# Half-swaps of x issued earlier, and the output transposes of the second MLP moved into a projection

**Profiler page.** The page is one execution under the profiler, slowest core; times in us unless marked ns, Lnnn a source line. Parts: engine busy times, 40 slices in busy tenths (PEclk is TensorE's granted clock), DMA queues, the critical chain, the costliest instruction groups (busy, mean ns, idle before and its releaser), DMA issues.

```text
span 1234.2 us, 28442 instructions
## 1 busy us (share of the span) xinstructions
PE 1200.6 (97%) x10792; PEld 1039.5 (84%) x10792; DVE 907.6 (74%) x1393; ACT 743.2 (60%) x1262; POOL 367.5 (30%) x297
## 2 busy tenths in 40 slices
PE   4998999999999999999999999999999999999997
PEld 4777888888888888888888889999999989999986
DVE  8887888888888888888756666666666656666665
ACT  4454544445444454444558777777777777777775
POOL 5200000000000000000025555555555655555554
PEclk9899999999999999999999999999999999999999
DMA  9304211222111221121322212211221222012200
GB/s 224 92 26 122 83 58 51 57 83 83 57 51 57 83 83 57 51 57 51 105 76 78 65 52 64 64 45 32 64 64 51 64 64 63 20 58 64 64 1 27
DMA packets 29151, 80.52 MB, mean 65 GB/s; under 512 B 2500, under 2 KB 17474, under 8 KB 28992
## 3 DMA queue, kind: packets, MB, share of 16 engines
q1 hardware_dynamic: 29120, 80.08, 22.2%
HBM read 49.40 MB, written 18.87 MB: 55 GB/s over the span
## 4 chain that ended last, share of the span: by engine, by line
PE 46%; issue 26%; POOL 20%; DVE 4%; ACT 1%; SPq 1%; DMA 1%; POOLq 1%; DVEq 0%; ACTq 0%
PE up L858 29%; POOL gl L361 20%; PE acc L862 16%; SPq L233 1%; DMA xS<-xT 1%; DVE hid L679 1%; PE up L922 1%; DVE gl L695 0%; PE acc L1016 0%; POOLq L363 0%; ACT hid L444 0%; DVE xs L763 0%; DVE mixed L588 0%; POOL w1l L335 0%; DVE y_a L773 0%
## 5 line engine op out<-in xcount | busy, mean ns | idle before, releaser
L361 POOL TENSOR_TENSOR gl<-hid,gh 128x512 fp32r<-128x512 f32 x254 | 323.6, 1296 | 240.6 <-ACT gh L487 240.6
L719 DVE SCALAR_TENSOR_TENSOR tapw<-up,tapw 128x512 f32<-128x512 f32 x256 | 164.8, 686 | 105.5 <-ACT tapw L480 105.5
L858 PE MATMUL up<-xS,w1h 64*128 64x512 f32 x1152 | 237.6, 388 | 0.5 <-DVE mixed L588 0.5
L727 DVE TENSOR_TENSOR hid<-tapw,up 128x512 f32<-128x512 f32 x256 | 164.4, 684 | 86.1 <-ACT tapw L494 85.8
L444 ACT ACTIVATE hid<-up 128x512 f32<-128x512 f32 x192 | 115.0, 599 | 183.2 <-PE up L858 183.2
L480 ACT ACTIVATE tapw<-up 128x512 int32<-128x512 f32 x256 | 139.3, 596 | 135.3 <-PE up L858 135.2
L457 ACT ACTIVATE gh<-hid 128x512 fp32r<-128x512 f32 x192 | 121.5, 633 | 136.9 <-DVE hid L679 136.3
L858 PE MATMUL up<-xT,w1h 64*128 64x512 f32 x1152 | 195.5, 390 | 4.7 <-DVE hid L679 3.7
L862 PE MATMUL acc<-gh,wo 64*128 64x512 f32 x1152 | 196.7, 392 | 2.6 <-DVE y_a L631 2.6
L679 DVE TENSOR_TENSOR hid<-hid,up 128x512 f32<-128x512 f32 x192 | 131.5, 685 | 77.3 <-ACT hid L444 76.3
L354 POOL TENSOR_TENSOR w2l<-raw,w2h 128x384 fp32r<-128x384 f32 x8 | 8.1, 1016 | 573.6 <-ACT w2h L384 573.6
(11 more groups left out here) (99 smaller groups left out, 2015.4 us busy)
## 6 DMA issues: line engine op xcount, KB each, us to landing
xs<-in_x_dram SPq DMA_DIRECT2D x14, 960.0 KB
first_mlp_out<-outs SPq DMA_DIRECT2D x16, 768.0 KB, 3.3
xT<-first_mlp_out SPq DMA_DIRECT2D x16, 768.0 KB, 4.8
xS<-first_mlp_out SPq DMA_DIRECT2D x32, 384.0 KB, 6.7
xS<-xT SPq DMA_DIRECT2D x30, 384.0 KB, 4.9
out_dram<-outs SPq DMA_DIRECT2D x16, 384.0 KB, 2.6
raw<-in_moe_w_in_dram SPq DMA_DIRECT2D x16, 96.0 KB, 2.6
xs<-in_moe_w_out_dram SPq DMA_DIRECT2D x1, 1536.0 KB, 7.6
```

Source lines behind the costliest of these rows:

```text
L361: nc.gpsimd.tensor_tensor(gl[:, r, :], hid[:, r, :], gh[:, r, :], ALU.subtract).then_inc(lo2, 1)
L719: nc.vector.scalar_tensor_tensor(fracs[:, r % 2, h, :], two(up, r)[:, h, :], QUARTER, turns[:, h, :], op0=ALU.add, op1=ALU.subtract).then_ ...
L727: nc.vector.tensor_tensor(two(hid, r)[:, h, :], fracs[:, r % 2, h, :], two(up, r)[:, h, :], ALU.mult).then_inc(prod2_done, 1)
L858: return nc.tensor.matmul(up[:, bank, :], w[low][rows, k, cols], x_part[rows, u, part, :], start=n == 0, stop=n == PASSES - 1)
```

**Timings so far.**

- time, median of 3: 1233.12 us (1232.67 to 1233.47)
- the profiled execution: its time: 1236.14 us
- its span: 1234.2 us
- TensorE matmul busy: 1200.6 us, 97%
- VectorE busy: 907.6 us, 74%
- ScalarE busy: 743.2 us, 60%
- GpSimd busy: 367.5 us, 30%
- mean granted TensorE clock: 0.993

**Reference program.**

```python
def _moe_ref(x, w_gate, w_val, w_out):
    gate = 1.0 / (1.0 + np.exp(-(x @ w_gate)))
    val = x @ w_val
    return (gate * val @ w_out).astype(np.float32)

def _moe2_ref(x, w_in, w_out):
    h = x @ w_in
    g = h * np.cos(h)
    return (g @ w_out).astype(np.float32)

def reference(...):
    attn_out = _attn_ref(x, weight_gen)     # (2, 4096, 192)
    x = attn_out.reshape(8192, 192)
    x = _moe_ref(x=x, **moe_kwargs)
    return _moe2_ref(x=x, **moe2_kwargs)
```

**Patch.** It has three parts. In the first MLP the swapped copies of the next tile are issued ahead of the load of x, and the 16 loads of the second MLP's weights move behind the second turn's swap and load of x. In the second MLP the transposes move from after the third down projection to after the third of its five pairs, with their wait ahead of that pair; ScalarE copies the transposed output out in two instructions, the low part first, and the sums wait for one or both. At the end, ScalarE makes the high parts of the last two steps half by half, and GpSimd and VectorE share the low parts.

```diff
-            def turn(t, parity):
+            def turn(t, parity, behind_swap=None):
+                swap_halves(t + 1, parity)
                 sp.wait_ge(att, (t + 2) * ATT_OPS)
                 load_x(t + 3, parity)
-                swap_halves(t + 1, parity)
+                if behind_swap:
+                    behind_swap()
                 store_y1(t)
             turn(0, 1)
             sp.wait_ge(w1_lo, F1)
             sp.wait_ge(wo1_lo, 2 * F1 // CH)
-            load_w2()
-            turn(1, 0)
+            turn(1, 0, behind_swap=load_w2)
...
+                sp.wait_ge(turned_top, t * 2 + 3)
                 sp.wait_ge(y2_ready, t + 2)
                 sp.dma_start(out_v[t], ysum[:, :, 0:D]).then_inc(y_stored, 16)
...
-            for r in range(RING - 2):
-                split_hidden(TILES * F2 // RING - 1, r)
+            pool.wait_ge(last_hi, 1)
+            nc.gpsimd.tensor_tensor(gl[:, 0, :], hid[:, 0, :], gh[:, 0, :], ALU.subtract).then_inc(lo2, 1)
...
-                nc.scalar.activation(ysum.rearrange("p j (q d) -> p j q d", d=DB)[:, :, 0:4:3, :],
-                                     up[:, 0, :].rearrange("p (j q d) -> p j q d", j=TJ, q=2),
-                                     ACT.Copy).then_inc(turned_top, 1)
+                turned_bank = up[:, 0, :].rearrange("p (j q d) -> p j q d", j=TJ, q=2)
+                nc.scalar.activation(ysum[:, :, D:], turned_bank[:, :, 1, :], ACT.Copy).then_inc(turned_top, 1)
+                nc.scalar.activation(ysum[:, :, 0:DB], turned_bank[:, :, 0, :], ACT.Copy).then_inc(turned_top, 1)
...
+            def segment2_last(t):                     # ScalarE
+                j = t * TWOS + TWOS - 1
+                for r in range(AHEAD + 2, TWOS - 1):
+                    step2(t, r)
+                last_hi_of(j - 1, TWOS - 2)
+                turns_of(j, TWOS - 1)
+                cos_of(j, TWOS - 1)
+                last_hi_of(j, TWOS - 1)
+                output2_copy(t)
+                output2_top(t)
...
-                dve.wait_ge(turned_top, t + 1)
+                dve.wait_ge(turned_top, t * 2 + 2)
...
+            def last_lo_of(n):                        # VectorE
+                dve.wait_ge(last_hi, n - (F2 - 5))
+                nc.vector.tensor_tensor(gl[:, n % RING, :], hid[:, n % RING, :], gh[:, n % RING, :],
+                                        ALU.subtract).then_inc(last_lo, 1)
+            def segment2_last(t):                     # VectorE
+                for r in range(AHEAD + 2, TWOS - 1):
+                    step2(t, r)
+                last_lo_of(F2 - 3)
+                step2(t, TWOS - 1)
+                last_lo_of(F2 - 2)
+                last_lo_of(F2 - 1)
+                output2_sum(t)
+                output2_bottom(t)
...
                 down_half(bottom, 1, a_lo, h, False, False)
+                if ahead_of_last_a:
+                    ahead_of_last_a()
                 down_half(top, 0, a_hi, l, False, stop)
                 last_a = down_half(bottom, 1, a_hi, l, False, stop)
                 if stop:
                     last_a.then_inc(down_a_done, 1)
+                if between:
+                    between()
...
-                if ahead_of_last:
-                    ahead_of_last()
                 down_half(top, 2, b_both, l, False, stop)
...
                 if r == AHEAD + 2:
+                    pe.wait_ge(turned_top, t * 2 + 1)
                     pe.wait_ge(y2_ready, t + 1)
...
-                    down2(t + 1, 2, ahead_of_last=lambda: wait_turn_back(t, (t + 1) * TWOS + (AHEAD + 1), 4))
-                    turn_back(0)
-                    turn_back(1)
+                    down2(t + 1, 2, ahead_of_last_a=lambda: wait_turn_back(t, (t + 1) * TWOS + (AHEAD + 1), 4),
+                          between=turn_back_both)
                     down2(t + 1, 3)
```

More of the change, by code:

```diff
@@ L511, in last_hi_of, with segment2 @@
                     nc.scalar.activation(two(gh, r)[:, h, :], two(hid, r)[:, h, :], ACT.Copy).then_inc(last_hi, 1)
-            def segment2(t, last=False):
+            def segment2(t):
                 for r in range(AHEAD + 2, TWOS):
                     step2(t, r)
[L516 to L524, removed]
+                step2(t + 1, 0)
+                step2(t + 1, 1, ahead_of_cos=lambda: output2_copy(t))
+                step2(t + 1, 2)
+                step2(t + 1, 3, behind_turns=lambda: output2_top(t))
+            def segment2_last(t):
[8 more added lines that the diff above has]
+                output2_top(t)
             act.wait_ge(consts, 1)
@@ L572, in _ @@
                 segment2(t)
-            segment2(TILES - 1, last=True)
+            segment2_last(TILES - 1)
         @block.vector
@@ L739, in step2, with segment2 @@
                     at_end()
[L741 to L747, removed]
+            def last_lo_of(n):
+                dve.wait_ge(last_hi, n - (F2 - 5))
+                nc.vector.tensor_tensor(gl[:, n % RING, :], hid[:, n % RING, :], gh[:, n % RING, :],
+                                        ALU.subtract).then_inc(last_lo, 1)
+            def segment2(t):
                 for r in range(AHEAD + 2, TWOS):
                     step2(t, r)
[L750 to L758, removed]
+                step2(t + 1, 0)
+                step2(t + 1, 1, ahead_of_prod=lambda: output2_sum(t))
+                step2(t + 1, 2)
+                step2(t + 1, 3, ahead_of_prod=lambda: output2_bottom(t))
+            def segment2_last(t):
[7 more added lines that the diff above has]
+                output2_bottom(t)
             for t in range(2):
@@ L767, in _ @@
             nc.vector.memset(prob[:, 1, :], 0.0).then_inc(y2_ready, 1)
+            nc.vector.memset(prob[:, 2, :], 0.0).then_inc(turned_top, 1)
             nc.vector.memset(prob[:, 0, :], 0.0).then_inc(y_stored, 16)
@@ L862, in down_half, with down @@
                 return nc.tensor.matmul(acc[:, bank, :], lhs[rows, :], g[rows, :], start=start, stop=stop)
-            def down(tile, wo, r, start, stop, ahead_of_last=None):
+            def down(tile, wo, r, start, stop, ahead_of_last_a=None, between=None):
                 a_hi, b_both, a_lo = wo[:, 0:P], wo[:, P:2 * P], wo[:, 2 * P:]
@@ L892, in down1, with down2 @@
                 down(t, wo1[:, f, :], f % RING, f == 0, f == F1 - 1)
-            def down2(t, f, last=False, ahead_of_last=None):
-                if last and f >= F2 - 2:
-                    pe.wait_ge(last_lo, f - (F2 - 3))
+            def down2(t, f, last=False, ahead_of_last_a=None, between=None):
+                if last and f >= F2 - 3:
+                    pe.wait_ge(last_lo, f - (F2 - 4))
                 else:
@@ L901, in down2 @@
                     pe.wait_ge(wo2_lo, 2 * (f // CH + 1))
-                down(t + TILES, wo2_chunk(f // CH)[:, f % CH, :], f % RING, f == 0, f == F2 - 1, ahead_of_last)
+                down(t + TILES, wo2_chunk(f // CH)[:, f % CH, :], f % RING, f == 0, f == F2 - 1,
+                     ahead_of_last_a, between)
             def wait_turn_back(t, ups, quarters):
@@ L917, in turn_back, with turn_back_both @@
                     ins.then_inc(turned, 1)
+            def turn_back_both():
+                turn_back(0)
+                turn_back(1)
             def transpose_half(rows, bank, q, j):
```

**After the run.** New time over old: 0.9947, so faster.

The changed kernel takes 1226.8 us (median of 5, 1225.83 to 1227.41) against 1233.12 us (median of 5, 1232.67 to 1233.47): 6.3 us less, a ratio of 0.9947 with a 95% interval of 0.9933 to 0.9962, which is 4.7 to 8.3 us. That is inside the range, and 0.4 us from the forecast time.

What follows compares the result with a forecast made beforehand. TensorE was taken to set the time, its matmuls busy for 97% of the span, so only its waits could be won. 1233.1 - 4.7 (swap) - 1.2 (end) = 1227.2 us, range 1223.8 to 1229.6.

Steps and rivals of the forecast that it cites:

- 4.7 us for the earlier swap: First MLP, third tile: TensorE's 3.0 us wait for the swapped copy goes, plus 1.7 us of lost clock; together 4.7 us.
- 0 for the moved transposes: Second MLP: up projection's 2.5 us of waits (13 times) stay, since earlier transposes don't bring VectorE's last addition forward; nothing counted.
- 1.2 for the end: Last projections: TensorE's 1.2 us wait for GpSimd's low part goes, as halved high parts let low parts start earlier.
- with the swap first the copy lands before it is wanted: First MLP, third tile: swapped copy issued ahead of the weight loads should land in time, removing TensorE's 3.0 us wait.
- 1.7 of clock: Around the swapped-copy wait: 3.4 us at half speed, from 0.92 and 0.74 granted in two 5 us stretches, loses 1.7 us.
- runs through: Second MLP: VectorE reaches its copies after its subtraction ends at 919.06, then works unbroken to the addition's end at 919.89.
- the forecast's other case: Second MLP: the transposes' 2.5 us are won as well, giving 1224.7 us; no separate chance given.
- The forecast's way to slower: Second MLP: earlier wait for products and sums holds TensorE 0.6 us in 15 tiles, 9 us, 1236 us; slower given 0.04.
- VectorE's extra work gives back some 0.2 us: At the end: VectorE's added work costs some 0.2 us of the 1.2 us won from GpSimd's low part.
- the 0.2 us counted for it: At the end: the low part copied out first gains about as much as VectorE's extra work gives back, some 0.2 us.

**Why the time came out as forecast, and three terms did not.**

The sum was right by luck, through errors that cancel. The forecast was 1227.2 us and the kernel takes 1226.8, but its terms were 4.7 us for the earlier swap, 0 for the moved transposes and 1.2 for the end, and the traces show 3.4, 2.4 and 0.3.

**The main cause of the gain** is the order of SyncE's DMAs. In the kernel before, the swapped copy of the third tile stood behind the loads of the second MLP's weights, and TensorE waited 3.0 us for it and then ran at the lower clock for some us. With the swap put first alone, the kernel took 1229.44 us instead of 1233.58, ratio 0.9972 (0.9960 to 0.9984), and the wait was gone. That is 3.4 of the 6.3 us, by the traces. The step that with the swap first the copy lands before it is wanted held.

**The size of that term was off.** It was taken as the wait of 3.0 us plus 1.7 of clock, 4.7 in all. Both went: every trace with the swap first grants full clock from 110 to 120 us, where the kernel before and the three kernels that kept the late swap show 0.83 to 0.87. But the tile became only 3.4 us shorter, 43.60 to 40.22 us between two sets of transposes. The failed step is to have priced a wait without asking which engine would be late next. ScalarE was: an exponential and two table loads, 4.2 us in one block, had begun under TensorE's wait. With the wait gone TensorE waits 0.74 us for VectorE's product, which waits for ScalarE's sigmoid, and 0.23 us for VectorE's sum soon after; with the slow restarts behind them these waits cost 1.5 us, and 1.3 of the 4.7 did not come. With the swap put first alone the same waits came, of 0.72 and 0.21 us. That ScalarE's block causes them is read from the traces; no kernel with that block elsewhere was run. The same kind of block stands one tile earlier in the changed kernel, at 70.88 to 74.92 us. ScalarE's copy of `y_a` comes only behind it, at 75.40, VectorE's sum at 76.14, and TensorE waits 2.65 us for the sum. The kernel before has that wait too: the change left it there, and it is longer than either of the new ones.

**The moved transposes were counted as nothing, and this step was wrong.** The prediction said that VectorE "runs through" from the end of its subtraction to the end of its addition, so that earlier transposes could not help. It does not run through: between its copy and its addition it waited for ScalarE's copy of the low part, which ended at 919.44, and the addition started at 919.47. The row of waits named VectorE as what TensorE waited for, the last link only. The two starts, 918.98 and 919.47, lie 0.49 us apart; without the wait they lie 0.33 apart. With the transposes moved and ScalarE's copy split, and nothing else changed, the kernel took 1231.63 us instead of 1233.58 (ratio 0.9979, 0.9964 to 0.9994), and a tile of the second MLP 35.37 instead of 35.53 us, 2.4 us over the 15 borders of tiles. The transposes moved alone give the same 35.37 us, the copy split alone 35.41. So here the forecast's other case held, the one in which the transposes' 2.5 us are won as well.

The forecast's way to slower, that the earlier wait of the transposes for their inputs would hold TensorE 0.6 us a tile, did not happen: no trace with the transposes moved has such a wait.

**The end was counted as 1.2 us and brought 0.3.** The wait of 1.2 us for GpSimd's low part did go, but one of 1.22 us for VectorE's came two projections later. The failed term is "VectorE's extra work gives back some 0.2 us"; it gave back all of the 1.2 but 0.1. That work, one subtraction of two operands in SBUF, takes 0.69 us in the first MLP with GpSimd idle, and here took 1.82 us beside GpSimd's subtraction of 1.30 us, and all of VectorE's work on the last step came behind it. It ended 0.54 us after GpSimd's did. (The low part copied out first did gain the 0.2 us counted for it: from the start of VectorE's last copy to the store it took 0.90 instead of 1.07 us.) With VectorE making both low parts and GpSimd none, the first of VectorE's subtractions still met GpSimd's work on the step before for 0.58 us: it took 1.12 us and again ended 0.54 us after GpSimd's, and the second, free of it, took 0.68. The end was 0.6 us shorter than in the changed kernel; with GpSimd making both, 1.2 us shorter (one execution each). The Trainium skill, "SBUF — State Buffer", section "Who interferes with whom", states that a VectorE instruction with two SBUF inputs contends with a GpSimd instruction that reads SBUF, and that one with at most one SBUF input, outside the modes that use both ports, does not. The traces agree on both: 1.82 against 0.69 us for the first kind, 1.29 us for two of the second kind, with their other operand in PSUM, both beside GpSimd and without it.

**What to carry to other kernels.**

A wait that is taken away is worth its length less what lay hidden under it: look at what the other engines did during it, ScalarE's table loads above all, before pricing it. When VectorE or ScalarE ends a wait of TensorE, follow the chain one link further back and compare the distance between its instructions with the distance elsewhere; a shorter one elsewhere points to a hidden wait. And before work is shared between VectorE and GpSimd in a tail, check that VectorE's instruction has no two operands in SBUF.

**What the runs showed of the hardware.**

The same idle time of TensorE does not always cost clock. In the first MLP TensorE idles 2.6 to 2.7 us for `y_a` in all eight traces, somewhere from 74 to 80 us. Only the profiled execution of the kernel before came out of it at the lower level:

```profile
79.87 1.10 PE L862 MATMUL acc<-gh,wo 64*128 64x512 f32 x4 [2.65 <-DVE y_a L631]
78.00:81.00 3.00, 1.13 (x6) 0.95 (x8) 2.48 (x4) 2.47 (x6) 0.00 (x0) 0.84 0.00 0
81.00:84.00 3.00, 3.00 (x18) 2.35 (x18) 2.97 (x5) 0.63 (x1) 0.00 (x0) 0.59 0.00 0
```

and that of the changed kernel at 2.4 GHz throughout:

```profile
76.88 0.72 PE L876 MATMUL acc<-gh,wo 64*128 64x512 f32 x4 [2.65 <-DVE y_a L639]
78.00:81.00 3.00, 3.00 (x30) 2.45 (x28) 2.97 (x5) 1.22 (x3) 0.00 (x0) 1.00 0.00 0
81.00:84.00 3.00, 3.00 (x30) 2.49 (x28) 3.00 (x6) 2.21 (x5) 0.00 (x0) 1.00 0.00 0
```

In the kernel before, the 0.16 and 0.41 missing in these two windows of 3 us make 1.7 us, and the windows from 32 to 40 us, at 0.53 and 0.62, lack up to 3.4 more. That is enough for the 4.2 us by which the two spans differ more (10.5 us) than the medians (6.3). The idle time for the swapped copy, 3.04 to 3.45 us, was followed by the lower level in all four traces that have it (0.83 to 0.87 granted over the 10 us from 110 to 120 us). So a clock loss read from one trace is sure only where several executions show it.
